# Natural token order in the DRAM scratch tensors, and 24 neighbouring output rows per partition

## The chip, the cores and the metric

One core of a Trainium2 chip runs the whole program in one launch. The metric is the device time of that core in microseconds; three runs of the kernel before gave 538.4, 539.89 and 541.03 us, median 539.89. The hardware profiler recorded one more execution.

## The reference

The inputs are q, k, v and an output gate of shape (4, 8, 768, 40) and two gates of shape (4, 8, 768). What is computed, shortened:

```python
# 1. recurrent attention, per batch and head, for t in 0..767
C = f * C + i * outer(v_t, k_t);  n = f * n + i * k_t      # f, i stabilised by a running maximum
y_t = sigmoid(o_t) * (C @ q_t) / max(|n . q_t|, 1)
x = y.transpose(0, 2, 1, 3).reshape(3072, 320)             # 3072 tokens: 4 batches x 768
# 2. mixture of experts, top 1 of 8
e = argmax(x @ w_gate); g = softmax(x @ w_gate)[e]
x = g * relu(x @ w1[e]) @ w2[e]                             # w1 320x1024, w2 1024x320
# 3. soft mixture, 32 slots, 4 for each of 8 experts
d = softmax(x @ phi, over tokens); slots = d.T @ x
slot_out = relu(slots @ w1b) @ w2b                          # by expert
out = softmax(x @ phi, over slots) @ slot_out               # (3072, 320) float32
```

## The kernel before

The kernel is written by hand for each engine: five instruction streams (SP issues most DMAs, then GpSimd, ScalarE, VectorE, TensorE), tied by semaphores. There is no scheduler; what stands first in a stream runs first.

Tokens are worked in tiles of 128, one token per partition. A natural token number is `t * 128 + p`, with tile `t` in 0..23 and partition `p`. The program has four stages.

1. Attention, 24 steps (about 0 to 168 us of the profile). Each step ends with a 128x320 tile `xs` of finished tokens, and SP's `store` (L385) writes it to the DRAM scratch tensor `x_tokens` (`x_dram`). Row `p * 24 + t` of that tensor gets token `(t, p)`, so the 128 rows of one store are 24 rows, or 30,720 bytes, apart.
2. Routing (about 168 to 196 us). VectorE finds each token's expert and its place among that expert's tokens. TensorE turns this round with 24 accumulating matmuls (L1411): for each of 31 slot tiles of 128 slots it gives, in PSUM, `t + 1` and `p` of the token in the slot (both 0 for a slot with no token). VectorE makes the row number from them: `slot_i` (L1071) for the gathers and `slot_row` (L1073) for the scatters, and later `pen` and `back_i` (L1091 to L1094), which send a slot with no token to a row of its own behind the 3072 real ones. `slots_known` (L1072) lets GpSimd start to gather. Meanwhile TensorE runs matmuls that compute nothing (`keep_warm`, L1258).
3. Hard experts, 31 slot tiles (196 to 485 us). GpSimd gathers the rows of each tile from `x_tokens` (`gather`, L618, recorded at L629). TensorE does both layers and the logits for the soft mixture. For each group of four tiles the exponentials of 32 slot logits per token are scattered by GpSimd, 128 bytes per token, to the DRAM scratch tensor `combine_slots` (`scatter`, L653, recorded at L657), by the same row numbers.
4. Soft experts and output (485 us to the end). Two rounds of `soft1`, `soft_transpose`, `soft2` on TensorE. When all scatters have landed, ScalarE's stream issues one DMA (L852) that reads the 3072 rows back to `ctok`, 24 following rows per partition: partition `p` gets rows `24 p` to `24 p + 23`. These are turned round, and 24 matmuls (L1637) make 24 output tiles in PSUM. VectorE (L1248) and ScalarE (L869) copy them by turns to `fin`, and SP stores them in five DMAs (L463) for tiles 0-2, 2-6, 6-12, 12-18, 18-24 (`OUT_PARTS`). Since row `24 p + t` holds natural token `t * 128 + p`, tile `t` of `fin` is 128 neighbouring rows of the output, one per partition.

In the listing below, `DM` is 320, `NT` 24, `P` 128, `TILES` 31.

Of the kernel before, what the change touches and what calls it, by code (L numbers as in the profile page):

```python
# [20 lines left out]
ALU = mybir.AluOpType  # L21
# [8 lines left out]
P = 128  # L30
# [16 lines left out]
def build(nc, i_gate, f_gate, qk_rows, kvo_rows, w_gate, phi, w_rows, v_rows, out):  # L47
    B, H, S = i_gate.shape
    DM, E = w_gate.shape
# [5 lines left out]
    NT = B * C  # L55
# [13 lines left out]
    x_dram = nc.dram_tensor("x_tokens", (P * NT, DM), F32).ap()  # L69
    c_dram = nc.dram_tensor("combine_slots", (P * NT + P * TILES, SLOTS), F32).ap()  # L70

    with ExitStack() as ctx:
        offset_of = {}

        def sb(name, shape, dt=F32):
            tensor = ctx.enter_context(nc.sbuf_tensor(name, shape, dt))
            offset_of[name] = nc.sbuf_base - int(np.prod(shape[1:])) * (2 if dt == BF16 else 4)
            return tensor
# [6 lines left out]
        def sem(name):  # L85
            return ctx.enter_context(nc.semaphore(name))
# [75 lines left out]
        xs = [sb(f"xs{n}", [P, DP]) for n in range(3)]  # L162
# [27 lines left out]
        slot_tok = sb("slot_tok", [P, TILES])  # L190
        slot_gate = sb("slot_gate", [P, TILES])
        slot_i = sb("slot_i", [P, TILES], I32)
        slot_row = sb("slot_row", [P, TILES])
# [3 lines left out]
        pen = sb("pen", [P, TILES])  # L197
# [58 lines left out]
        def dynamic(x):  # L256
            return not isinstance(x, int)
# [7 lines left out]
        def weights_loaded(n):  # L265

            return 16 + 48 * n
# [4 lines left out]
        def soft_base(e):  # L272
            return {0: W[:, 2 * WN:3 * WN], 1: W[:, 0:WN], 2: arena[0][:, :], 3: ys[:, 0:VN], 4: arena[1][:, :], 5: W[:, WN:2 * WN],
                    6: ys[:, VN:VN + V1N], 7: W[:, 0:WN]}[e]
# [7 lines left out]
        def soft_w2(e, a, z):  # L282

            if e < 6:
                return soft_base(e)[:, V1N + a:V1N + z]
            return soft_base(0 if e == 6 else 2)[:, a:z]
# [40 lines left out]
        x_stored = [sem(f"x_stored{n}") for n in range(3)]  # L327
# [21 lines left out]
        out_sem = sem("out_sem")  # L349
# [12 lines left out]
        def tile_of_step(i):  # L362
            c, b = ORDER[i]
            return b * C + c


        @block.sync
        def _(sp):
            sp.dma_start(gf[:, :], f_gate.rearrange("b h s -> (b h) s")).then_inc(gates_in, 16)
            sp.dma_start(gi[:, :], i_gate.rearrange("b h s -> (b h) s")).then_inc(gates_in, 16)  # L370

            def load(i):

                n = i % 3
                t = tile_of_step(i)
                if i >= 3:
                    sp.wait_ge(o_done, i - 2)
                sp.dma_start(qkT[n][0:QROWS].rearrange("p x n t -> p (x n t)"), qk_rows[t]).then_inc(qk_in[n], 16)
                if i >= 3:
                    sp.wait_ge(eo_ready, i - 2)  # L380
                    if i - 3 < STATES:
                        sp.wait_ge(c_done, i - 2)
                sp.dma_start(kvo[n], kvo_rows[t]).then_inc(kvo_in[n], 16)

            def store(i):  # L385
                sp.wait_ge(x_ready, i + 1)
                t = tile_of_step(i)
                dst = x_dram.rearrange("(p t) d -> p t d", t=NT)[:, t, :]
                sp.dma_start(dst, xs[i % 3][:, 0:DM]).then_inc(x_stored[i % 3], 16)

            def load_expert(e, slot, n, parts=(0, 1, 2)):

                if 0 in parts:
                    sp.wait_ge(weights_in, weights_loaded(n))
                base = slot * WN
                def expert(a, flat):
                    return (a[ds(e, 1)] if dynamic(e) else a[e:e + 1]).rearrange(flat)

                rows = expert(w_rows, "a p f -> (a p) f")
                for part_, (a, z) in enumerate(((0, 2 * F), (2 * F, W1N), (W1N, WN))):
                    if part_ in parts:
                        sp.dma_start(W[:, ds(base + a, z - a)], rows[:, a:z]).then_inc(weights_in, 16)

            def load_soft(e):
                sp.dma_start(soft_base(e)[:, 0:VN], v_rows[e]).then_inc(first_soft_in, 16)

            def load_soft_w1(e, a=0, z=V1N):
                sp.dma_start(soft_base(e)[:, a:z], v_rows[e][:, a:z]).then_inc(soft_w1_in, 16)  # L410

            def load_soft_w2(e):
                sp.dma_start(soft_w2(e, 0, W2N), v_rows[e][:, V1N:VN]).then_inc(soft_w2_in, 16)

            sp.sem_inc(weights_in, 16)
            for i in range(3):
                load(i)
            sp.dma_start(wg[:, 0:2, 0:E], w_gate[0:2 * P, :].rearrange("(k p) e -> p k e", p=P)).then_inc(small_in, 16)
            sp.dma_start(wg[0:KD[2][1], 2, 0:E], w_gate[2 * P:DM, :]).then_inc(small_in, 16)
            sp.dma_start(ph[:, 0:2, :], phi[0:2 * P, :].rearrange("(k p) e -> p k e", p=P)).then_inc(small_in, 16)  # L420
            sp.dma_start(ph[0:KD[2][1], 2, :], phi[2 * P:DM, :]).then_inc(small_in, 16)
            for i in range(3, NT):
                load(i)
                if i >= 4:
                    store(i - 4)
                if i % 2 == 0 and i <= 20:
                    e = (i - 4) // 6
                    load_expert(e, e, e, parts=((i - 4) // 2 % 3,))
            for i in range(NT - 4, NT):
                store(i)  # L430

            sp.wait_ge(routed, 1)
            for n in range(RING, E + RING):
                last = sp.value_load(tend_i[0:1, n - RING:n - RING + 1], min_val=0, max_val=TILES)
                sp.wait_ge(tiles_done, last + 1)
                if n < E:
                    load_expert(n, n % RING, n)
                elif n == E:
                    load_soft(0)
                    sp.wait_ge(g_done, (VN + GRP * DM - 1) // (GRP * DM))  # L440
                    load_soft(3)
                elif n == E + 1:
                    load_soft(1)
                    load_soft(2)
                    sp.wait_ge(g_done, (VN + V1N + GRP * DM - 1) // (GRP * DM))
                    load_soft_w1(6)
                else:
                    load_soft_w1(4)
                    load_soft_w1(5)
            load_soft_w2(4)  # L450
            load_soft_w2(5)

            sp.wait_ge(soft_h, 1)
            load_soft_w1(7, 0, F)
            sp.wait_ge(soft_h, 2)
            load_soft_w1(7, F, V1N)
            load_soft_w2(6)
            load_soft_w2(7)
            fin = ys[:, 0:NT * DM].rearrange("p (t d) -> p t d", d=DM)
            for a, z in OUT_PARTS:  # L460
                for n in range(2):
                    sp.wait_ge(f_copied[n], z // 2)
                sp.dma_start(out[a * P:z * P, :].rearrange("(t p) d -> p t d", p=P), fin[:, a:z, :]).then_inc(out_sem, 16)  # L463
            sp.wait_ge(out_sem, 16 * len(OUT_PARTS))


# [406 lines left out]
        def _(dve):  # L873
            v_ = nc.vector
            ch = Chain(dve, dve_chain)
# [117 lines left out]
            for i in range(NT + 2):  # L993
# [13 lines left out]
                if 1 <= i <= STATES:  # L1007
# [13 lines left out]
                                            op0=ALU.add, op1=ALU.mult))  # L1021
            ch.step(v_.tensor_reduce(pos[:, :], te(cmpb), AX.X, ALU.min))
            ch.step(v_.scalar_tensor_tensor(out=oh[:, :, :], in0=e_id, scalar=float(-E), in1=b8(pos[:, :]),
                                            op0=ALU.add, op1=ALU.is_equal))
# [41 lines left out]

            dve.wait_ge(r_slots, 1)
            tok = bank[5][:, 0:64].rearrange("p (a j) -> p a j", a=2)[:, :, 0:TILES]
            ch.step(v_.tensor_scalar(slot_tok[:, :], tok[:, 1, :], float(NT), None, ALU.mult))
            ch.step(v_.tensor_tensor(slot_tok[:, :], slot_tok[:, :], tok[:, 0, :], ALU.add))  # L1070
            ch.step(v_.tensor_scalar(slot_i[:, :], slot_tok[:, :], -1.0, 0.0, ALU.add, ALU.max))  # L1071
            dve.sem_inc(slots_known, 1)  # L1072
            v_.tensor_scalar(slot_row[:, :], slot_tok[:, :], -1.0, 0.0, ALU.add, ALU.max)  # L1073

            for n in range(3):
                ch.step(v_.tensor_copy(gate_part[:, n, :], gate[:, :]))
# [2 lines left out]
            for n in range(3):  # L1079
# [8 lines left out]
            ch.step(v_.tensor_copy(eot_i[0:1, :], eot[0:1, :]))  # L1088
            dve.sem_inc(routed, 1)

            ch.step(v_.tensor_scalar(pen[:, :], slot_tok[:, :], 1.0, -1.0, ALU.min, ALU.add))  # L1091
            ch.step(v_.tensor_tensor(back[:, :], pen[:, :], no_token[:, :], ALU.mult))
            ch.step(v_.scalar_tensor_tensor(out=back_i[:, :], in0=back[:, :], scalar=-1.0, in1=slot_row[:, :],
                                            op0=ALU.mult, op1=ALU.add))  # L1094
# [615 lines left out]
```

## Time and profile before

| what | value |
|---|---|
| median of 3 runs | 539.89 us |
| time of the profiled execution | 537.88 us |
| its span (first to last recorded instruction) | 536.1 us |
| TensorE busy | 91% of the span |
| GpSimd, VectorE, ScalarE busy | 61%, 54%, 37% |
| mean rate of all DMAs | 161 GB/s |
| output: first DMA issued, last copy ended, end of span | 522.8, 527.7, 536.1 us |

The profiled execution took 1.8 us more than its span, and 2.0 us less than the median. Busy shares are means over four stages with different limits, so a change in one stage has to be read in that stage: in the windows and the timeline, by what ends last there.

### The profile page before, as it was taken

To read this page: it belongs to the slowest core of one execution; us is meant where nothing else is said; L and a number is where in the kernel's file an instruction comes from. 1 tells how busy PE (TensorE), PEld (TensorE's weight loads), DVE (VectorE), ACT (ScalarE), POOL (GpSimd) and SP (SyncE) were. 2 spreads that over 40 slices of the span, in tenths; PEclk is the share of its full clock that TensorE was granted. 3 is DMA by queue.
4 is the path that set the end of the run, shared out by engine and by line. 5 is a ranking of instruction groups with operands and counts; after the bars stand their busy time and mean duration, and the time that the engine had idled before them with its cause. 6 is when DMAs were issued, how large, how long until landed. Compare 5 with 4: busy or idle time off the path is not lost.

```text
span 536.1 us, 11249 instructions
## 1 busy us (share of the span) xinstructions
PE 488.0 (91%) x3969; PEld 414.3 (77%) x3969; DVE 287.6 (54%) x591; ACT 196.4 (37%) x427; POOL 329.2 (61%) x301
## 2 busy tenths in 40 slices
PE   7879999999984298999999999999999999999982
PEld 6768888888772187998889898888988898886231
DVE  7887787777875957534334344344334344433023
ACT  2545454556642403233333334233332333331013
POOL 3877877878686056559898959697198424222100
PEclk9969999999996589999999999999999999999997
DMA  8168887987730033355271505060190373007918
GB/s 228 40 202 278 276 257 222 295 271 253 237 103 24 2 86 99 104 157 203 50 248 28 221 26 229 24 229 26 38 382 29 124 319 120 5 4 279 380 65 293
DMA packets 26114, 86.51 MB, mean 161 GB/s; under 512 B 4032, under 2 KB 14384, under 8 KB 22608
## 3 DMA queue, kind: packets, MB, share of 16 engines
q1 hardware_dynamic: 19264, 75.06, 40.6%
q0 software_dynamic: 2480, 5.59, 4.0%
q10 hardware_dynamic: 4320, 5.15, 2.7%
q8 instruction: 36, 0.59, 0.5%
q14 instruction: 14, 0.11, 0.1%
HBM read 72.67 MB, written 8.37 MB: 151 GB/s over the span
## 4 chain that ended last, share of the span: by engine, by line
PE 43%; POOL 19%; issue 17%; DVE 12%; DMA 6%; ACT 1%; POOLq 0%; DVEq 0%; ACTq 0%
DMA combine_slots<-gates,back_i 6%; PE bank L1453 5%; PE bank L1455 4%; PE bank L1454 4%; PE bank L1436 4%; DVE ys L954 4%; PE bank L1437 4%; PE bank L1438 4%; POOL hb L533 3%; PE bank L1258 3%; PE bank L1464 3%; POOL combine_slots L657 3%; PE bank L1319 3%; POOL W_low L612 2%; POOL W_high L645 2%
## 5 line engine op out<-in xcount | busy, mean ns | idle before, releaser
L1453 PE MATMUL bank<-W_high,h_high 128*128 x248 | 79.5, 321 | 0.7 <-DVE h_low L1177 0.7
L1454 PE MATMUL bank<-W_high,h_low 128*128 x248 | 76.6, 309 | 0.0
L1455 PE MATMUL bank<-W_low,h_high 128*128 x248 | 76.5, 309 | 0.0
L645 POOL TENSOR_TENSOR W_high<-W,ones 128x3072 fp32r<-128x3072 f32 (+1 forms) x12 | 58.6, 4886 | 28.1 <-PE bank L1455 28.1
L612 POOL TENSOR_TENSOR W_low<-W,W_high 128x3072 fp32r<-128x3072 f32 (+1 forms) x12 | 75.2, 6268 | 0.9
L945 DVE RECIPROCAL hb<-hb 128x320 f32<-128x320 f32 x24 | 51.7, 2152 | 30.2 <-POOL hb L533 30.2
L828 ACT ACTIVATE h_high<-bank 128x512 fp32r<-128x512 f32 x62 | 33.7, 595 | 88.0 <-PE bank L1464 80.9
L657 POOL DMA_INDIRECT combine_slots<-gates,back_i x31 | 29.8, 961 | 54.6 <-ACT gates L808 25.5
L1162 DVE TENSOR_SCALAR hb<-bank 128x512 f32<-128x512 f32 x31 | 21.4, 691 | 77.2 <-PE bank L1440 77.2
L1436 PE MATMUL bank<-W_high,x_high 128*128 x124 | 51.9, 419 | 1.5 <-DVE x_high L1157 1.4
L1437 PE MATMUL bank<-W_high,x_low 128*128 x124 | 48.6, 392 | 0.0
L1453 PEld LDWEIGHTS bank<-W_high,h_high 128*128 128x128 f32 x248 | 46.6, 188 | 2.4 <-issue 2.4
L1438 PE MATMUL bank<-W_low,x_high 128*128 x124 | 48.5, 391 | 0.0
L1177 DVE TENSOR_TENSOR h_low<-bank,h_high 128x512 fp32r<-128x512 f32 x62 | 39.9, 686 | 15.5 <-ACT h_high L828 14.4
L1302 PE MATMUL bank<-ys 128*128 128x123 f32 (+2 forms) x384 | 47.9, 280 | 0.0
L1302 PEld LDWEIGHTS bank<-ys 128*128 128x128 f32 x384 | 46.4, 198 | 0.6 <-issue 0.2
L1454 PEld LDWEIGHTS bank<-W_high,h_low 128*128 128x128 f32 x248 | 46.7, 188 | 0.0
L1455 PEld LDWEIGHTS bank<-W_low,h_high 128*128 128x128 f32 x248 | 46.6, 188 | 0.0
L629 POOL DMA_INDIRECT ys<-x_tokens,slot_i x29 | 31.7, 1092 | 23.3 <-DMA ys<-x_tokens,slot_i 17.8
L1103 DVE COPY yc<-pen 128x1 f32<-128x1 f32 x31 | 4.8, 154 | 66.9 <-PE bank L1455 62.9
L707 ACT ACTIVATE x_high<-bank 128x384 fp32r<-128x384 f32 x31 | 15.2, 491 | 57.5 <-PE bank L1319 55.9
L1284 PEld LDWEIGHTS bank<-ys 48*128 48x128 f32 x384 | 24.4, 193 | 12.3 <-issue 11.7
(272 smaller groups left out, 1073.2 us busy)
## 6 DMA issues: line engine op xcount, KB each, us to landing
W<-in_moe_w_w_dram SPq DMA_DIRECT2D x11, 1280.0 KB, 8.8
ys<-in_kvo_rows_dram SPq DMA_DIRECT2D x24, 484.0 KB, 5.2
ys<-in_qk_columns_dram SPq DMA_DIRECT2D x24, 448.0 KB, 4.9
W<-in_moe_w_w_dram SPq DMA_DIRECT2D x8, 1024.0 KB, 5.6
W<-in_moe_w_w_dram SPq DMA_DIRECT2D x2, 2560.0 KB, 9.5
xs<-ys ACTq DMA_DIRECT2D x29, 160.0 KB
W<-in_moe_w_w_dram SPq DMA_DIRECT2D x9, 512.0 KB, 5.9
x_tokens<-xs SPq DMA_DIRECT2D x24, 160.0 KB, 4.6
```

What stands on the lines that cost most here:

```text
L612: g.tensor_tensor(W_low[:, w], W[:, w], W_high[:, columns(e % 2, part_)].bitcast(F32), ALU.subtract).then_inc(w_split[part_], 1)
L645: g.tensor_tensor(W_high[:, columns(e % 2, part_)], w, ones[:, 0:1].broadcast_to(list(w.shape)), ALU.mult).then_inc(high_ready, 1)
L657: g.indirect_dma_start(c_dram, bass.IndirectOffsetOnAxis(ap=back_i[:, j:j + 1], axis=0), cexp[:, j, :], None).then_inc(c_stored[j % 2], 16)
L945: v_.reciprocal(eo[i % 3], eo[i % 3]).then_inc(recip_ready, 1)
L1177: v_.tensor_tensor(h_low[:, 4 * g:4 * g + 4, :], bank[2 + g][:, :].rearrange("p (k t) -> p k t", k=4), h_high[:, 4 * g:4 * g + 4, :].bitca ...
L1302: last = mm(bank[5][:, h * DA:z * DA], pr[i % 2][h % 2][:, h // 2, :], vt[i % 3][:, h:z, :].rearrange("p h d -> p (h d)"), start=True, sto ...
L1436: mm(dst, x_high[n][:, kk, :], high, start=(kk == 0), stop=False)
L1437: mm(dst, x_low[n][:, kk, :], high, start=False, stop=False)
L1438: mm(dst, x_high[n][:, kk, :], w1_at(W_low, slot, kk, half_, P), start=False, stop=False)
L1453: mm(dst, h_high[:, kk, :], high, start=(kk == 0), stop=False)
L1454: mm(dst, h_low[:, kk, :], high, start=False, stop=False)
L1455: last = mm(dst, h_high[:, kk, :], w2_at(W_low, slot, kk), start=False, stop=(kk == NF - 1))
```

## The change

Both scratch tensors get natural row numbers: token `(t, p)` is row `t * 128 + p`. One store of a tile now writes 128 following rows of `x_tokens`. The row number of a slot becomes `max(128 * (t + 1) - 128, 0) + p`, made in two VectorE instructions; `slot_row` is a copy of `slot_i`. The `pen` of a slot with no token is made from `min(slot_tok, 0) / 128`, which is -1 for such a slot and 0 for others, as it was before.

The read of `combine_slots` is not changed in the text, and so partition `p` now gets natural tokens `24 p` to `24 p + 23`. The output tile `u` then holds token `24 p + u` in partition `p`, and the DMA that stores tiles `a` to `z` writes `z - a` following rows of the output from each partition.

```diff
@@ SP, store(i)
-                dst = x_dram.rearrange("(p t) d -> p t d", t=NT)[:, t, :]
-                sp.dma_start(dst, xs[i % 3][:, 0:DM]).then_inc(x_stored[i % 3], 16)
+                sp.dma_start(x_dram[t * P:(t + 1) * P, :], xs[i % 3][:, 0:DM]).then_inc(x_stored[i % 3], 16)
@@ SP, output, for a, z in OUT_PARTS
-                sp.dma_start(out[a * P:z * P, :].rearrange("(t p) d -> p t d", p=P), fin[:, a:z, :]).then_inc(out_sem, 16)
+                sp.dma_start(out.rearrange("(p u) d -> p u d", u=NT)[:, a:z, :], fin[:, a:z, :]).then_inc(out_sem, 16)
@@ VectorE, row numbers
-            ch.step(v_.tensor_scalar(slot_tok[:, :], tok[:, 1, :], float(NT), None, ALU.mult))
-            ch.step(v_.tensor_tensor(slot_tok[:, :], slot_tok[:, :], tok[:, 0, :], ALU.add))
-            ch.step(v_.tensor_scalar(slot_i[:, :], slot_tok[:, :], -1.0, 0.0, ALU.add, ALU.max))
+            ch.step(v_.tensor_scalar(slot_tok[:, :], tok[:, 0, :], float(P), float(-P), ALU.mult, ALU.add))
+            ch.step(v_.scalar_tensor_tensor(out=slot_i[:, :], in0=slot_tok[:, :], scalar=0.0, in1=tok[:, 1, :],
+                                            op0=ALU.max, op1=ALU.add))
             dve.sem_inc(slots_known, 1)
-            v_.tensor_scalar(slot_row[:, :], slot_tok[:, :], -1.0, 0.0, ALU.add, ALU.max)
+            v_.tensor_copy(slot_row[:, :], slot_i[:, :])
...
-            ch.step(v_.tensor_scalar(pen[:, :], slot_tok[:, :], 1.0, -1.0, ALU.min, ALU.add))
+            ch.step(v_.tensor_scalar(pen[:, :], slot_tok[:, :], 0.0, 1.0 / P, ALU.min, ALU.mult))
```

The end of SP's stream before, from the last weight loads on; the names in it are the destination, here the output, and the source, and behind them the shape that the DMA carries, one partition dimension first:

```order
L410 DMA W<-in_moe_w_w_dram 128x1024
L410 DMA W<-in_moe_w_w_dram 128x1536
L413 DMA W<-in_moe_w_w_dram 128x2560
L413 DMA arena<-in_moe_w_w_dram 128x2560
L463 DMA out_dram<-ys 128x2x320
L463 DMA out_dram<-ys 128x4x320
L463 DMA out_dram<-ys 128x6x320 x3
```

The same place in the changed kernel, whose lines are one lower in number:

```order
L409 DMA W<-in_moe_w_w_dram 128x1024
L409 DMA W<-in_moe_w_w_dram 128x1536
L412 DMA W<-in_moe_w_w_dram 128x2560
L412 DMA arena<-in_moe_w_w_dram 128x2560
L462 DMA out_dram<-ys 128x640
L462 DMA out_dram<-ys 128x1280
L462 DMA out_dram<-ys 128x1920 x3
```

The five output DMAs stand where they stood. Each carries one run per partition of 640, 1280 or 1920 elements where it had 2, 4 or 6 runs of 320.

VectorE's stream at the row numbers, before; `bank` is the PSUM tile that holds `t + 1` and `p`:

```order
L1065 RECIPROCAL gate<-gate 128x24
L1069 TENSOR_SCALAR slot_tok<-bank 128x31
L1070 TENSOR_TENSOR slot_tok<-slot_tok,bank 128x31
L1071 TENSOR_SCALAR slot_i<-slot_tok 128x31
L1073 TENSOR_SCALAR slot_row<-slot_tok 128x31
L1076 CAST gate_part<-gate 128x24
```

The same place now:

```order
L1064 RECIPROCAL gate<-gate 128x24
L1068 TENSOR_SCALAR slot_tok<-bank 128x31
L1069 SCALAR_TENSOR_TENSOR slot_i<-slot_tok,bank 128x31
L1072 CAST slot_row<-slot_i 128x31
L1075 CAST gate_part<-gate 128x24
```

One instruction of VectorE ahead of `slots_known` is gone. On the other engines the number and the order of instructions are the same.

## Rows read from the trace of the kernel before

**Rows 1.** The page: busy time by engine, and the chain's shares.

```profile
PE 488.0 (91%) x3969; PEld 414.3 (77%) x3969; DVE 287.6 (54%) x591; ACT 196.4 (37%) x427; POOL 329.2 (61%) x301
...
PE 43%; POOL 19%; issue 17%; DVE 12%; DMA 6%; ACT 1%; POOLq 0%; DVEq 0%; ACTq 0%
```

**Rows 2.** Windows: from:to, length, busy us by engine, PEclk, DMA share, GB/s.

```profile
205.00:485.00 280.00, 279.27 (x1911) 250.61 (x1910) 117.98 (x275) 93.47 (x207) 185.47 (x74) 1.00 0.35 126
485.00:522.00 37.00, 33.64 (x343) 15.47 (x345) 9.48 (x31) 4.46 (x13) 5.37 (x9) 1.00 0.66 262
503.00:511.00 8.00, 8.00 (x100) 2.58 (x96) 0.00 (x0) 0.60 (x1) 0.00 (x0) 1.00 1.01 421
...
523.00:535.00 12.00, 3.77 (x32) 2.15 (x30) 4.74 (x11) 4.37 (x11) 0.00 (x0) 0.81 0.95 328
```

**Rows 3.** Timeline of SP, output DMAs: start us, us, line, what.

```profile
522.78 0.39 SPq L463 DMA_DIRECT2D out_dram<-ys  x1
523.64 0.39 SPq L463 DMA_DIRECT2D out_dram<-ys  x1
525.02 0.37 SPq L463 DMA_DIRECT2D out_dram<-ys  x1
526.39 0.37 SPq L463 DMA_DIRECT2D out_dram<-ys  x1
527.77 0.46 SPq L463 DMA_DIRECT2D out_dram<-ys  x1
```

**Rows 4.** The page: DMA packets by size and by queue.

```profile
DMA packets 26114, 86.51 MB, mean 161 GB/s; under 512 B 4032, under 2 KB 14384, under 8 KB 22608
...
q1 hardware_dynamic: 19264, 75.06, 40.6%
q0 software_dynamic: 2480, 5.59, 4.0%
```

**Rows 5.** DMA issues: what, queue, count, KB each, median us to landing.

```profile
W<-in_moe_w_w_dram SPq DMA_DIRECT2D x11, 1280.0 KB, 8.8
...
x_tokens<-xs SPq DMA_DIRECT2D x24, 160.0 KB, 4.6
...
gates<-combine_slots ACTq DMA_DIRECT2D x1, 384.0 KB, 10.2
```

**Rows 6.** Timeline at the row numbers, VectorE and GpSimd.

```profile
188.03 0.19 DVE L1070 TENSOR_TENSOR slot_tok<-slot_tok,bank 128x31 f32<-128x31 f32 x1
188.26 0.18 DVE L1071 TENSOR_SCALAR slot_i<-slot_tok 128x31 int32<-128x31 f32 x1
...
188.79 1.20 POOL L629 DMA_INDIRECT xs<-x_tokens,slot_i  x1 [19.36 <-DVEq L1072]
```

**Rows 7.** Timeline at the first hard expert's tile, TensorE and VectorE.

```profile
187.07 6.38 PE L1258 MATMUL bank<-ident 128*128 128x256 f32 x16
...
194.04 1.96 PE L1258 MATMUL bank<-ident 128*128 128x256 f32 x8
196.07 0.50 PE L1436 MATMUL bank<-W_high,x_high 128*128 x1
...
195.47 0.28 DVE L1157 TENSOR_TENSOR x_high<-bank,x_high 64x128 fp32r<-64x128 f32 x1
```

**Rows 8.** Timeline where the last scatter has landed.

```profile
497.72 0.60 ACT L848 ACTIVATE hb<-bank 128x512 f32<-128x512 f32 x1 [3.79 <-PE bank L1589]
...
501.88 0.35 ACTq L852 DMA_DIRECT2D gates<-combine_slots  x1
502.03 0.22 DVE L1234 COPY hs<-bank 128x64 f32<-128x64 f32 x1 [0.82 <-PE bank L1599]
...
502.61 0.46 PE L1608 MATMUL bank<-W,hs 128*32 128x320 f32 x2 [0.69 <-ACT hs L855]
```

**Rows 9.** Timeline: TensorE turns the combine weights round; the last store.

```profile
513.91 0.82 PE L1615 MATMUL bank<-ident,gates 128*128 128x128 f32 x6
...
168.24 0.32 SPq L389 DMA_DIRECT2D x_tokens<-xs  x1
```

## The prediction

> **What bounds the kernel now.** I read the busy times first, then the chain of waits, then windows by stage. TensorE is busy 91% of the span and leads the chain with 43% [rows 1], but that is a mean over stages. From 205 to 485 us it is busy 279.27 of 280 us [rows 2]: nothing that a gather, a scatter or a row number does there can shorten the run, and a DMA must be very late to lengthen it. From 485 to 522 us it is busy 33.64 of 37 us; the idle rest lies at a few hand-overs. The last stage is different. TensorE's part of it is over early, the last output DMA is issued at 527.77 us [rows 3], and the span ends at 536.1 us: over 8 us in which the core only drains DMAs. From 523 to 535 us the 16 DMA engines are busy 95% of the time at 328 GB/s [rows 2]. 12 us x 328 GB/s is 3.94 MB, and the output is 3072 x 1280 B = 3.93 MB, so this window is the output and nothing else. The end of the program is bound by the rate of these writes.
>
> How are they cut? The page counts 14,384 - 4,032 = 10,352 packets from 512 B to 2 KB [rows 4]. Rows of 1280 B give this number: 24 x 128 of the stores to the scratch tensor, 3072 of the output, 29 x 128 of the copies `xs<-ys`, and 496 left for the 31 scatters, 16 each. So every output row is a packet of its own. A packet takes 0.95 x 16 x 12 us / 3072 = 59.4 ns, which is 21.6 B/ns for one DMA engine. Just before, from 503 to 511 us, mostly weight rows of 10 KB are read (1280 KB over 128 partitions, [rows 5]): 421 GB/s at a share of 1.01 [rows 2], 26.05 B/ns for an engine, so 393 ns for 10,240 B. Bytes alone don't explain the output's time; something is paid per packet.
>
> **The change part by part.** The costs are measured on the profiled execution, 537.88 us for a span of 536.1 us.
>
> *Output DMAs.* The same five DMAs carry one run per partition, of 2560, 5120 and three times 7680 B: 5 x 128 = 640 packets for 3072. With a straight line through the two points (1280 B, 59.4 ns) and (10,240 B, 393 ns) a byte costs 333.6 / 8960 = 0.0372 ns and a packet 11.7 ns. That makes 107, 202 and 298 ns for the three sizes. Each of 16 engines has 8 packets of each DMA: 8 x (107 + 202 + 3 x 298) = 9.6 us, for 8 x 24 x 59.4 = 11.4 us now. That is 1.8 us less. But will the data be there? Bytes start about 0.9 us behind the first issue (11.4 us of work at a share near 1, ended at 535, began near 523.7, against 522.78 [rows 3]). The first DMA then runs 8 x 107 ns = 0.86 us, to 524.56; the second is issued at 523.64 and its bytes are ready at 524.56. So it is just in time. The second lasts 1.6 us, to 526.2, and the third is ready at 525.9; the fourth (ready 527.3, wanted 528.6) and fifth (ready 528.7, wanted 530.9) are early. A tenth of a microsecond for such gaps leaves **-1.7 us**. The bounds: if all bytes moved at 26.05 B/ns, 3.93 MB / 16 / 26.05 = 9.4 us, a gain of 2.0 us; if the rate belongs to writing and not to the packets' size, nothing. The two points differ in direction too, reads from DRAM against writes to it, and no row shows a large write. I take the line, since it is drawn through the nearest rows, and keep 0 and 2.0 as the ends.
>
> The Trainium skill speaks to this twice. Its page "DMA: Bandwidth & Descriptors", section "Why small descriptors are slow (HBM only)", names a fixed cost of about 3 cycles for a packet of 32-byte beats. As an estimate from that page, 43 beats for 40 would become 243 for 240, about 0.6 us less here rather than 1.7. Its page "HBM Reference", section "Specifications (TRN2)", gives a core's share as about 358 GB/s and says that a core streaming alone goes well above it. The trace agrees for reads, 421 GB/s [rows 2]; no run here shows it for large writes, and if the lower figure capped writes, nothing would be gained.
>
> *Row numbers.* One VectorE step goes: 188.26 - 188.03 = 0.23 us from the start of L1070 to that of L1071 [rows 6]. GpSimd's first gather waits for exactly this and starts up to 0.23 us sooner. What hides it is TensorE: 6.38 us of empty matmuls from 187.07 us, which wait for nothing from VectorE, then more from 194.04 to 196.00 us; the first real matmul starts at 196.07 us, when its last input has been ready since 195.47 + 0.28 = 195.75 us [rows 7]. So 0 to -0.07 us there; I take 0. Were the cover gone, the price of the whole edit would be the 0.23 us. The new instruction reads PSUM and writes integers as its neighbours of 0.18 to 0.19 us do; even at twice that it would stay inside the 0.25 us of slack. The new copy of `slot_row` and the new `pen` stand for instructions of the same size.
>
> *Stores to `x_tokens`.* Same count and size, 160 KB each, 4.6 us to landing [rows 5]. Their rows are now neighbours instead of 30,720 B apart. The last is issued at 168.24 us [rows 9], 20 us ahead of the first gather. They share the DMA engines with attention's loads, but hide behind that stage's work. 0, give or take 0.3 us.
>
> *Gathers.* Same packets; a tile's tokens come from rows closer together. TensorE's 279.27 of 280 us [rows 2] cover all but the first two. 0.
>
> *Scatters and their reading back.* The last scatter gates ScalarE's stream: it is free at 497.72 + 0.60 = 498.32, issues the read back at 501.88, and only then copies what `soft2` waits for; TensorE goes on at 502.61 [rows 8]. VectorE's half of that input is ready at 502.03 + 0.22 = 502.25. So a scatter that lands sooner gives at most about 0.3 us, and one that lands later by d costs d. The drawn inputs, put through the reference's routing, fill 28 of the 31 slot tiles; the last three scatters send only slots with no token, to the same rows as before. So 0, with -0.3 as its end. The read back, 10.2 us from 501.88 to 512.1 us [rows 5, 8], stays 1.8 us ahead of the transposes at 513.91 [rows 9], and its own 3072-byte runs don't change.
>
> The sum: -1.7 us on 537.88 us, 536.2 us for an execution like the profiled one. The median of the runs stands 2.0 us above that execution, so **538.2 us** for the median.
>
> **Rivals.**
>
> *The write rate is a rate of bytes.* Then 640 packets take as long as 3072 and the change moves the end by 0 to -0.6 us: 539.6 us. For it: no large write in the trace. Against it: writes at 21.6 B/ns and reads at 26.05 differ by 17%, and the packet's size is the plain difference between them.
>
> *Everything counts.* The tail gives 2.0 us, the last scatter 0.3, the routing 0.2, and neighbouring rows make DMAs of the attention stage a little quicker, 0.3: -2.8 us, 537.1 us. Against it: the covers named above.
>
> *Slower: large writes at a fixed pitch collide.* All runs of an output DMA now start 30,720 B apart, where neighbouring partitions wrote neighbouring rows. If DMA engines in step then meet in the same part of the memory, the rate of the writes falls. The slowest queue on the page sets a price: 5.59 MB in 4.0% of 16 x 536.1 us is 16.3 B/ns [rows 4], and 3.93 MB at this take 15.1 us for 11.4, +3.7 us: 543.6 us. It decides as soon as large writes fall below today's 21.6 B/ns. For it: the pitch is new at this size. Against it: the stores to `x_tokens` have had this very pitch, and land in 4.6 us among attention's loads.
>
> **How the numbers follow.** Forecast 0.62, byte rate 0.22, everything 0.08, collision 0.08. A difference under 0.5%, 2.7 us, can't be told from none in this kernel. The forecast is -1.7 and thus "same"; with the scatter of the runs (538.4 to 541.03) it can pass 2.7 us in one case of eight. Faster: half of "everything" and an eighth of the forecast with something for a stage that I hold covered, 0.15. Slower: the collision, 0.08. Same: 0.77. The likeliest time is 538.2 us. Range: the low end is 539.89 - 2.8 with 0.9 for the scatter of medians, 536.2; the high end is no gain and the same scatter, 540.8. The collision is left out.
>
> **What would show it.** Right: 26,114 - 2,432 = 23,682 packets on the page, 11,312 under 2 KB; the last output DMA issued as long after the first as now (5.0 us); after that issue about 6.6 us to the end of the span for 8.3; over 400 GB/s in windows of the output; from 205 to 485 us nothing moved. Byte rate: fewer packets, and still 350 GB/s. Collision: under 300 GB/s. The row numbers' 0.23 us would show as an earlier first gather with the first real matmul unmoved against `keep_warm`. The forecast is wrong if the span changes by more than 1 us ahead of the first output DMA.

## The result: 0.42% faster, and the profile after

The changed kernel took 536.55 us (median of 22 runs) and the kernel before, beside it, 539.15 us (22 runs). The ratio is 0.9958 with a 95% interval of 0.9939 to 0.9977: 2.3 us less, between 1.2 and 3.3. A second comparison on one chip, 12 runs against 24, gave 0.9963 (0.9935 to 0.999). The forecast was 1.7 us less and a median of 538.2 us. The ratio leaves out three of the 44 runs, slow ones of over 546 us; the medians hold them all. The median came 1.65 us below the forecast's: the kernel before has a median of 539.15 us over 22 runs for the 539.89 us of the three that the forecast started from (0.7 us), and the runs gave 2.6 us between the medians for 1.7 (0.9 us). The profiled execution took 536.3 us for 537.88, its span 534.5 us for 536.1.

The page first: DMA packets by size, and what the queues took (packets, MB, share of 16 engines).

```profile
span 534.5 us, 11248 instructions
...
DMA packets 23682, 86.51 MB, mean 162 GB/s; under 512 B 4032, under 2 KB 11312, under 8 KB 20176
...
q1 hardware_dynamic: 16832, 75.06, 40.0%
q0 software_dynamic: 2480, 5.59, 4.1%
```

Against [rows 4] 2432 packets are gone, and no byte: 3072 fewer below 2 KB, and 640 more between 2 and 8 KB. One instruction is gone too, VectorE's.

Windows of the changed kernel, columns as in [rows 2]. The row from 524 to 532 us has the output alone:

```profile
205.00:485.00 280.00, 279.26 (x1911) 250.42 (x1910) 117.60 (x275) 93.69 (x207) 182.74 (x74) 1.00 0.35 126
...
523.00:535.00 12.00, 3.79 (x32) 2.16 (x30) 4.76 (x11) 4.39 (x11) 0.00 (x0) 0.75 0.80 328
...
524.00:532.00 8.00, 2.79 (x26) 1.50 (x20) 3.76 (x9) 3.39 (x8) 0.00 (x0) 0.81 1.01 412
```

And the same stretch of the kernel before:

```profile
524.00:532.00 8.00, 2.77 (x26) 1.50 (x20) 3.74 (x9) 3.37 (x8) 0.00 (x0) 0.90 1.02 351
```

With the DMA engines full in both, 412 GB/s go out for 351. Over the whole output, 523 to 535 us, the same 328 GB/s x 12 us = 3.94 MB need 0.80 x 12 x 16 = 153.6 us of DMA engines' time for 0.95 x 12 x 16 = 182.4 us: 9.6 us each for 11.4. TensorE's row from 205 to 485 us did not move.

The output DMAs of the changed kernel, first and last (timeline of SP):

```profile
522.80 0.34 SPq L462 DMA_DIRECT2D out_dram<-ys  x1
...
527.79 0.33 SPq L462 DMA_DIRECT2D out_dram<-ys  x1
```

They are issued when they were [rows 3], to 0.02 us. From the first of them to the end of the span it is 534.5 - 522.80 = 11.7 us, for 13.3 us. So in these two profiles the whole difference, 1.6 us, lies behind the first output DMA.

### The profile page after: what moved, and what is told of

The parts are those of the page before. It is cut to its first block, busy times and chain, and to the rows that moved or that the text cites. A ratio compares the mean times of both kernels' runs of the same rounds, so it can differ in the third digit from the quotient of the medians.

```text
span 534.5 us, 11248 instructions
## 1 busy us (share of the span) xinstructions
PE 488.0 (91%) x3969; PEld 413.9 (77%) x3969; DVE 288.5 (54%) x590; ACT 196.9 (37%) x427; POOL 327.9 (61%) x301
## 4 chain that ended last, share of the span: by engine, by line
PE 59%; DVE 16%; POOL 11%; issue 10%; DMA 2%; ACT 1%; DVEq 0%; POOLq 0%; SPq 0%; ACTq 0%
PE bank L1452 7%; PE bank L1453 7%; PE bank L1454 7%; PE bank L1435 6%; PE bank L1436 5%; PE bank L1437 5%; PE bank L1463 5%; PE bank L1318 4%; DVE ys L953 4%; POOL hb L532 3%; PE bank L1439 3%; PE bank L1438 3%; PE bank L1588 2%; DVE ys L968 1%; POOL exp_rows L538 1%
## 5 line engine op out<-in xcount | busy, mean ns | idle before, releaser
L1176 DVE TENSOR_TENSOR h_low<-bank,h_high 128x512 fp32r<-128x512 f32 x62 | 40.0, 687 | 15.5 <-ACT h_high L827 13.9
L628 POOL DMA_INDIRECT ys<-x_tokens,slot_i x29 | 29.6, 1020 | 24.8 <-DMA ys<-x_tokens,slot_i 19.2
```

The source lines that it names most:

```text
L1176: v_.tensor_tensor(h_low[:, 4 * g:4 * g + 4, :], bank[2 + g][:, :].rearrange("p (k t) -> p k t", k=4), h_high[:, 4 * g:4 * g + 4, :].bitca ...
```

## The experiments

All kernels are the changed one with one more edit. Where no ratio is given, there was one profiled execution.

### small_out: the packets as before, the places in DRAM as changed

```diff
-            fin = ys[:, 0:NT * DM].rearrange("p (t d) -> p t d", d=DM)
+            fin = ys[:, 0:NT * DP].rearrange("p (t d) -> p t d", d=DP)[:, :, 0:DM]
...
-                s.activation(ys[:, t * DM:(t + 1) * DM], bank[t % 8][:, 0:DM], ACT.Copy, ...
+                s.activation(ys[:, t * DP:t * DP + DM], bank[t % 8][:, 0:DM], ACT.Copy, ...
```

VectorE's copies (L1247) likewise. `DP` is 384, so the rows of a partition no longer touch each other in SBUF.

> The changed kernel with one edit: the finished rows lie 384 instead of 320 elements apart in SBUF, so the output DMAs again carry 3072 packets of 1280 B, but to the new places in DRAM. Theory (packet size): the output window is 11.4 us long again, at 330 to 365 GB/s; the span ends 1.6 to 1.8 us later than in the changed kernel, 536.1 to 536.3 us, and the ratio to the kernel before is 1.000 but for the 0.2 us of routing. Rival (the new places in DRAM are better, or the ordered scratch rows sped the tail up): window of 9.5 us, over 400 GB/s, span 534.5 us, ratio 0.996.

Measured: ratio to the kernel before 0.9994 (0.9975 to 1.0013), median 537.56 us, where the changed kernel on the same chip had 536.18 us. The page has 26,114 packets again. The windows of small_out:

```profile
523.00:535.00 12.00, 3.11 (x28) 1.79 (x24) 4.08 (x9) 3.71 (x9) 0.00 (x0) 0.69 0.95 328
...
524.00:532.00 8.00, 2.11 (x20) 1.12 (x16) 3.08 (x7) 2.71 (x7) 0.00 (x0) 0.72 1.02 353
```

and its first output DMA:

```profile
522.12 0.39 SPq L462 DMA_DIRECT2D out_dram<-ys  x1
```

A share of 0.95 at 328 GB/s over the whole output is the kernel before's tail to the last digit, and 353 GB/s between 524 and 532 us stand for its 351, though the bytes go to the changed kernel's places. The fastest runs on this chip say the same: 537.06 us for the kernel before, 537.09 for small_out, 535.44 for the changed kernel. From the first output DMA to the end it is 535.4 - 522.12 = 13.3 us, for 11.7. So the size of the packets makes the 1.6 us, and the places and the scratch numbering make nothing of it. The span, 535.4 us, missed the expected 536.1 to 536.3: this execution came to its output 0.7 us earlier than the changed kernel's. It was ahead long before the output. The first matmul of the soft stage, in the changed kernel and then in small_out:

```profile
494.60 0.60 PE L1588 MATMUL bank<-W,s_T 128*4 128x512 f32 x2 [0.48 <-DVE s_T L1225]
```

```profile
493.99 0.60 PE L1588 MATMUL bank<-W,s_T 128*4 128x512 f32 x2 [0.47 <-DVE s_T L1225]
```

0.6 of the 0.7 us were won in the hard experts, where the edit changes nothing and both show TensorE busy 279.26 to 279.27 us of 280. What won them is not shown. A single execution can thus differ by this much, and a span alone is no evidence for 0.2 us.

### changed_again: the changed kernel on the same chip

> The changed kernel itself, on the same chip as the others. All theories: ratio 0.994 to 0.998 against the kernel before, output window at 400 GB/s or more. It is there to be set against small_out on one chip.

Measured: 0.9963 (0.9935 to 0.999), span 534.6 us, first output DMA at 522.94 us and 11.7 us from there to the end, as expected.

### half_rows: packets of 640 B

```diff
-            fin = ys[:, 0:NT * DM].rearrange("p (t d) -> p t d", d=DM)
+            fin = ys[:, 0:NT * DP].rearrange("p (t h d) -> p t h d", h=2, d=DP // 2)[:, :, :, 0:DM // 2]
...
-                sp.dma_start(out.rearrange("(p u) d -> p u d", u=NT)[:, a:z, :], fin[:, a:z, :]).then_inc(out_sem, 16)
+                sp.dma_start(out.rearrange("(p u) (h d) -> p u h d", u=NT, h=2)[:, a:z, :, :], fin[:, a:z, :, :]).then_inc(out_sem, 16)
```

The copies write two halves, with the same shape on both sides.

> The changed kernel, but each output row lies in two halves of 640 B in SBUF with a gap between, so the output is 6144 packets of 640 B. Theory (11.7 ns for a packet and 0.0372 ns for a byte): 35.5 ns a packet, 384 for each engine, 13.6 us of output, 288 GB/s, and the span ends 4.0 us later than in the changed kernel, near 538.5 us. Rival (a fixed share per 32-byte beats, 3 in 43 at 1280 B): 7 to 8% more than small_out at most, about 12 us. Rival (byte rate): no change from the changed kernel.

Measured: span 539.8 us. Windows of half_rows, the first with the whole output in it:

```profile
523.00:539.00 16.00, 3.92 (x32) 2.30 (x32) 4.89 (x11) 4.52 (x11) 0.00 (x0) 0.72 0.87 246
524.00:537.00 13.00, 2.92 (x26) 1.62 (x24) 3.90 (x9) 3.52 (x9) 0.00 (x0) 0.73 0.96 268
```

A packet took 0.87 x 16 x 16 us / 6144 = 36.2 ns, for 35.5 expected: the line holds below its two points as well. The beats rival, 12 us in all, is out: 384 x 36.2 ns = 13.9 us. But the end came 5.3 us later than in the changed kernel, not 4.0. SP's stream shows something new, the fourth and fifth DMA together and then the fifth alone:

```profile
526.55 4.89 SPq L462 DMA_DIRECT2D out_dram<-ys  x2
...
528.02 3.42 SPq L462 DMA_DIRECT2D out_dram<-ys  x1
```

The last issue began when its data was there, and took 3.42 us where 0.33 us are usual. With this many small packets the issuing itself was held back; how was not looked into. It does not explain the missing time, though. It was over at 531.44 us, and behind it the DMA engines were no busier than before:

```profile
532.00:538.00 6.00, 0.00 (x0) 0.00 (x0) 0.00 (x0) 0.00 (x0) 0.00 (x0) 0.50 0.95 270
```

The packets alone account for 4.3 us (13.9 for 9.6 us of each engine). A share of 0.95 to 0.96 all through the output, where the larger packets reach 1.01, is worth some 0.7 us more. Why the share is lower stays open.

### one_out: one DMA of 30,720-byte runs

```diff
-        OUT_PARTS = ((0, 2), (2, 6), (6, 12), (12, 18), (18, NT))
+        OUT_PARTS = ((0, NT),)
```

> The changed kernel with one output DMA for all 24 tiles, issued when the last copy has ended: 128 runs of 30,720 B. Theory (11.7 ns for a packet and 0.0372 ns for a byte): 8 x (11.7 + 1143) ns = 9.2 us of transfer, 425 GB/s, where the five DMAs took 9.5 us; so from the issue to the end of the span 0.9 + 9.2 + 1.3 = 11.4 us, and the span ends 4.7 us later than in the changed kernel, since the DMA starts 5 us later, near 539.2 us. Rival (writes are capped near the 355 GB/s of small ones once all cores' copies are quiet, and the five DMAs' 415 GB/s is a burst): 11.1 us of transfer.

Measured: span 541.0 us, one issue at 529.70 us. Windows of one_out:

```profile
529.00:541.00 12.00, 0.00 (x0) 0.00 (x0) 0.67 (x2) 0.30 (x1) 0.00 (x0) 0.63 0.77 328
531.00:539.00 8.00, 0.00 (x0) 0.00 (x0) 0.00 (x0) 0.00 (x0) 0.00 (x0) 0.58 1.00 430
```

0.77 x 12 x 16 us / 128 = 1155 ns a packet, and the line gives 11.7 + 1143 = 1155. 11.3 us from issue to end, for 11.4. Large writes went at 430 GB/s with nothing else running, so there was no cap near 355. The span is 1.8 us above what I expected, since this execution came to its first copy 1.9 us late: TensorE was busy 276.84 of the 280 us from 205 to 485. The edit doesn't touch that stage, and what held it there stays open.

### scratch_only: the numbering without the larger packets

```diff
-                    act.dma_start(ctok, c_dram[0:P * NT, :].rearrange("(p t) s -> p t s", t=NT)).then_inc(c_back, 16)
+                    act.dma_start(ctok, c_dram[0:P * NT, :].rearrange("(t p) s -> p t s", p=P)).then_inc(c_back, 16)
...
-                sp.dma_start(out.rearrange("(p u) d -> p u d", u=NT)[:, a:z, :], fin[:, a:z, :]).then_inc(out_sem, 16)
+                sp.dma_start(out[a * P:z * P, :].rearrange("(t p) d -> p t d", p=P), fin[:, a:z, :]).then_inc(out_sem, 16)
```

> The kernel before with only the scratch tensors' numbering and the row numbers changed: the combine rows are read back in 3072 runs of 128 B, so that the output tiles and their 1280-byte packets are as before. Theory: the numbering alone gives nothing but VectorE's step; the reading back needs 192 packets for each engine of 11.7 + 4.8 = 16.5 ns, 3.2 us where 8 x 126 ns = 1.0 us were, all beside the weight loads; it lands about 1 to 2 us later, near 513 to 514 us, where TensorE wants it at 513.9; the span ends between 536.1 and 537.5 us, and from first output DMA to the end 13.3 us. Rival (scattered rows near each other speed up scatters and their landing): the second soft stage starts earlier than 502.3 us, first output DMA before 522 us.

Measured: span 537.0 us, 13.3 us from the first output DMA (523.74 us) to the end. The chain of waits of scratch_only (start, us, what):

```profile
501.44 13.34 DMA gates<-combine_slots
514.78 0.04 issue
514.82 0.87 PE bank L1614 x6
```

The read back took 13.34 us for 10.1, as 128-byte runs, and landed at 514.78 us, later than the 513 to 514 expected, and TensorE waited for it with the transposes that started at 513.93 us in the changed kernel: 0.9 us lost, and 537.0 - 0.9 = 536.1 us is the span of the kernel before. TensorE's hard experts were as before (279.27 us of 280). So the numbering alone gives nothing; it pays only because the one unchanged read of 24 following rows then puts neighbouring tokens in a partition. It also shows that the other way, natural output tiles from natural scratch rows, cost 0.9 us in this execution.

### dve3: VectorE's third step put back

```diff
-            ch.step(v_.scalar_tensor_tensor(out=slot_i[:, :], in0=slot_tok[:, :], scalar=0.0, in1=tok[:, 1, :],
-                                            op0=ALU.max, op1=ALU.add))
+            ch.step(v_.tensor_scalar(back[:, :], slot_tok[:, :], 0.0, None, ALU.max))
+            ch.step(v_.tensor_tensor(slot_i[:, :], back[:, :], tok[:, 1, :], ALU.add))
```

> The changed kernel with one more chained VectorE instruction ahead of the first gather, as many as before. Theory A (VectorE's own queue gates the first expert's matmul, which follows x_high by 0.3 us in both profiles): the first matmul on W_high moves 0.2 to 0.25 us later than in the changed kernel against the end of the routing matmuls (195.78 - 187.19 = 8.59 us there, so 8.8 us); the hard experts end 0.2 us later; the first output DMA is not moved, since a weight load gates the second soft round near 506.9 us: span within 0.1 us of 534.5. Rival B (the empty matmuls cover the step, as predicted): the first matmul does not move. Rival C: the 0.2 us goes through to the end, span 534.7 us.

Measured: TensorE in the timeline of dve3, the last routing matmuls, the last empty ones and the first expert's:

```profile
186.51 0.50 PE L1410 MATMUL bank<-token_hot,rowhot 128*128 128x64 bf16 x6 [0.48 <-DVE rowhot L1057]
...
192.73 1.96 PE L1257 MATMUL bank<-ident 128*128 128x256 f32 x8
195.77 0.50 PE L1435 MATMUL bank<-W_high,x_high 128*128 x1 [1.08 <-DVE x_high L1156]
```

The same of the changed kernel:

```profile
193.25 1.96 PE L1257 MATMUL bank<-ident 128*128 128x256 f32 x8
195.78 0.50 PE L1435 MATMUL bank<-W_high,x_high 128*128 x1 [0.57 <-DVE x_high L1156]
```

From the end of the routing matmuls to the first expert's matmul it is 8.76 us in dve3, 8.59 us in the changed kernel (from 187.19) and 8.81 us in the one before. VectorE's last instruction ahead of it, in the changed kernel and then in dve3:

```profile
195.19 0.28 DVE L1156 TENSOR_TENSOR x_high<-bank,x_high 64x128 fp32r<-64x128 f32 x1
```

```profile
195.14 0.28 DVE L1156 TENSOR_TENSOR x_high<-bank,x_high 64x128 fp32r<-64x128 f32 x1
```

It ends 0.31 and 0.35 us before TensorE starts. The empty matmuls ended 1.1 us (dve3) and 0.6 us (changed) ahead of it, and the row names VectorE as what TensorE waited for. So the step was not covered: theory A, and rival B is out. scratch_only, which has the short routing, has empty matmuls as long as the kernel before (6.37 us for 6.38), and yet its first expert starts as in the changed kernel, 8.59 us behind the routing matmuls (187.23) and 0.31 us behind VectorE (195.51):

```profile
187.05 6.37 PE L1257 MATMUL bank<-ident 128*128 128x256 f32 x16
...
195.82 0.49 PE L1435 MATMUL bank<-W_high,x_high 128*128 x1
```

All eight traces with two steps have 8.58 to 8.60 us there, and the two with three steps 8.76 and 8.81. How far the 0.17 us travel is another matter. Theory A had the hard experts end 0.2 us later. They did not: the first matmul of the soft stage came at 494.37 us in dve3 and at 494.60 in the changed kernel, which is 307.36 and 307.41 us behind the routing matmuls. So the step's cost was lost inside the hard experts, among differences of single executions that are larger than it. dve3's first output DMA went out at 522.81 us and its span is 534.5 us, the same as the changed kernel's. Theory A forecast that, but its reason is not shown by it, since the 0.2 us were gone before they could reach the weight load. The wait for that load is there:

```profile
506.97 0.59 PE L1588 MATMUL bank<-arena,s_T 128*4 128x512 f32 x1 [0.31 <-DMA W<-in_moe_w_w_dram]
```

### later_read: the scatter's gate moved

```diff
-                if q == 0:
-                    for n in range(2):
-                        act.wait_ge(c_stored[n], 16 * ((TILES + 1 - n) // 2))
-                    act.dma_start(ctok, c_dram[0:P * NT, :].rearrange("(p t) s -> p t s", t=NT)).then_inc(c_back, 16)
                 act.wait_ge(hs_clear, q + 1)
...
                              ACT.Copy).then_inc(hs_ready, 1)
+                if q == 0:
+                    for n in range(2):
+                        act.wait_ge(c_stored[n], 16 * ((TILES + 1 - n) // 2))
+                    act.dma_start(ctok, c_dram[0:P * NT, :].rearrange("(p t) s -> p t s", t=NT)).then_inc(c_back, 16)
```

> The changed kernel with ScalarE's wait for the last scatter and the reading back put behind the copy that soft2 waits for. Theory (two gates in the soft stage: the last scatter's landing, then the weights of expert 7): soft2 starts 0.2 to 0.3 us earlier, at 502.0 to 502.1 us against the changed kernel's 502.34, and TensorE then waits for the weights near 506.9 us; first output DMA at 522.8, span 534.5 us. Rival (the weights land when they are wanted by chance only): all of it moves 0.3 us earlier, span 534.2 us.

Measured: span 534.4 us, first output DMA at 522.78 us. The chain of later_read:

```profile
500.31 6.58 DMA W<-in_moe_w_w_dram
506.89 0.04 issue
506.94 5.71 PE bank L1588 x48
```

ScalarE made its copy at 500.93 us for 502.06, and `soft2` began at 502.10 us for the changed kernel's 502.34, with the first soft matmul at 494.58 us for 494.60. TensorE then waited for the first-layer weights of expert 7, which landed at 506.9 us. So the 0.24 us were won and lost again, as the theory said. The changed kernel and dve3 have this wait too. The kernel before has none, and not because the weights and TensorE came level: SP's DMA of these weights took 4.9 us to land there and 6.6 us in the changed kernel, as the traces of the two have it, the kernel before first:

```profile
L410 SPq DMA_DIRECT2D W<-in_moe_w_w_dram x1: 328/328/328, 500.5 to 500.5; - x1
...
DMA to landing us min/median/max: 4.9/4.9/4.9
```

```profile
L409 SPq DMA_DIRECT2D W<-in_moe_w_w_dram x1: 327/327/327, 500.3 to 500.3; - x1
...
DMA to landing us min/median/max: 6.6/6.6/6.6
```

That is 505.4 us, 1.5 us before TensorE wanted them at 506.94, and 506.9 us. In the kernels here with an unchanged order of loads this DMA took 4.9 us (the kernel before) and 5.7 to 6.8 us (the eight with the new numbering). Whether this comes from the numbering or from chance is not shown. In small_out the chain shows no wait for weights:

```profile
495.96 5.25 DMA combine_slots<-gates,back_i
501.20 0.02 issue
501.22 0.35 ACTq L851
...
501.95 4.51 PE bank L1607 x64
506.46 1.70 PE bank L1588 x13
```

There the last scatter landed at 501.20 us, `soft2` started at 501.95, and the second round at 506.28 us, 0.7 us ahead of the changed kernel. SP issues the load when TensorE has ended its first soft round. That was 0.6 us earlier in this execution, at 499.72 us, and with 5.8 us to landing the weights were there at 505.5. So this gate is not at a fixed time: it opens 4.9 to 6.8 us after TensorE's first round. A TensorE that comes earlier to the soft stage as a whole moves it along; what is won between the first round and the second waits there when the landing is slow.

### later_read_w2: both gates moved

The edit of later_read, and with it:

```diff
             load_soft_w2(4)
-            load_soft_w2(5)
...
             load_soft_w1(7, F, V1N)
+            load_soft_w2(5)
             load_soft_w2(6)
             load_soft_w2(7)
```

> The last one, and the second-layer weights of expert 5 loaded behind the first-layer weights of expert 7 instead of ahead of them. Theory: both gates of the soft stage are gone; expert 7's weights land before 505 us, TensorE runs through from 502.0 us, the first output DMA is at 522.2 to 522.5 us, the span is 534.0 us and the ratio to the kernel before 0.994 to 0.996. Rival: the weights moved back are late for the second soft2, or the read back is late for the transposes at 513.9 us, and the gain is lost or the span ends 0.5 to 2 us later.

Measured: 0.999 (0.9957 to 1.0023), span 535.2 us: the rival. The chain of later_read_w2:

```profile
500.94 14.36 DMA arena<-in_moe_w_w_dram
515.30 0.14 issue
515.44 4.55 PE bank L1607 x64
```

The first gate was open: ScalarE's first instruction of the second round came at 508.68 us, for 509.87 in later_read (0.7 of these 1.2 us this execution was ahead already at its first soft matmul, 493.89 us for 494.58). But the last load in the row, expert 7's second-layer weights, now stood behind expert 5's and landed at 515.30 us, and the second `soft2` began 0.7 us later than in the kernel before (515.44 us for 514.73). The DMA engines have little room here: in the kernel before their share is 1.01, 1.02, 0.90 and 1.01 in the four windows of 5 us from 490 to 510 us, which suggests that the order of the loads mostly chooses who waits.

## Why the prediction was right, point by point

**Output DMAs, -1.7 us.** Right in mechanism and size. The line drawn through two sizes held at three more places, to 2%: 36.2 ns at 640 B (35.5 by the line), 153.6 us of all engines' time for the mixed packets of the changed kernel (16 x 9.62 = 153.9), 1155 ns at 30,720 B (1155). All three are writes, so the worry that the two points differed in direction is gone. So is another one: the window behind the 10,240-byte point also held the reading back of `combine_slots` in 3072-byte runs (501.88 to 512.1 us), which the prediction passed over. The page "DMA: Bandwidth & Descriptors" of the Trainium skill, section "Why small descriptors are slow (HBM only)", has about 3 cycles a packet, by which, in the prediction's estimate, 0.6 us would have been gained. The profiles gained 1.6 us, and half_rows puts about 12 ns a packet there, so the trace does not agree and the measurement decides. The Trainium skill's page "HBM Reference", section "Specifications (TRN2)", says that a core streaming alone goes above its share of 358 GB/s; by one_out, 430 GB/s, the trace agrees, for writes too.

**The data would be there just in time.** Right: the share is 1.01 from 524 to 532 us.

**Row numbers, covered.** Wrong in the step, without harm to the sum. The prediction took 195.75 us, the end of VectorE's instruction, against 196.07 us, the start of TensorE's, for 0.25 us of slack behind the empty matmuls. But TensorE starts 0.31 to 0.35 us behind that instruction in all ten traces, whether the empty matmuls ended 1.1 us earlier (dve3) or ran as long as in the kernel before (scratch_only). That was the time of the hand-over, not slack. The first gather did start 0.2 us sooner (1.33 us behind the routing matmuls for 1.53), and the first real matmul moved with it (8.59 us for 8.81), where the prediction had it unmoved. The step was worth 0.17 to 0.22 us at the first expert's matmul. By the first soft matmul that can no longer be told from the differences of single executions, so the 0 in the sum was harmless for a reason that the prediction did not have.

**Scatters, 0 to -0.3 us.** The value 0 was right for the end, and that was luck in part. `soft2` began 0.27 us sooner in the changed kernel (502.34 us for 502.61), nearly the whole of the bound. But TensorE then waited 0.28 us for the weights of expert 7, which had landed 1.5 us early in the kernel before, so that nothing in its trace warned of them. The two cancel to the 0.02 us by which the first output DMA moved.

**Stores, gathers.** The stores land in 4.4 us for 4.6, and the routing matmuls end at 187.19 us for 187.26, within the 0.3 us allowed. The hard experts are unmoved, 279.26 of 280 us. The experiments have 279.26 or 279.27 us there too, all but one_out. This busy time hides differences of 0.6 us in when the stage ends, as small_out shows.

**The collision at a fixed pitch.** Out, by 412 GB/s at that pitch.

**What stays open.** The runs say 2.3 us (1.2 to 3.3), the profiles 1.6. On one chip the median of small_out is 1.4 us above the changed kernel's, and 0.7 us below the kernel before's, whose interval includes no difference. The fastest runs on that chip differ by 1.6 us, just the tail; those of the 22 and 22 runs by 2.3 (538.05 and 535.71 us). The routing step and the wait for weights could give such a rest in executions where the weights land early, as in the kernel before; that is argued, not shown. It is also open why this load took 4.9 us in one trace and up to 6.8 in others, and what put two executions 0.6 to 0.7 us ahead in the hard experts (small_out, later_read_w2).

## What to carry to other kernels

Where a program ends in a drain of DMAs, read its window: a share of 1 with fewer GB/s than in another window of the same trace is a sign that small packets cost something each, and two such windows give a line from which the gain can be worked out before anything is built. A permutation that is free elsewhere (row numbers of a scratch tensor) can be used to make the runs of the last store long. An instruction that ended 0.3 us before its consumer started was not covered here: look how long that gap is where nothing else holds the consumer. A gain ahead of a stage that waits for DMAs is not a gain until those DMAs have been looked at too, also where the trace shows them early. And before a difference of 0.2 us between two single executions is put down to a stage, compare when the two entered it.

## What the runs showed of the hardware

A packet between SBUF and DRAM cost about 12 ns of its DMA engine and 0.037 ns a byte: writes of 640 B (36.2 ns), 1280 B (59.4) and 30,720 B (1155), and reads of mostly 10,240 B (393), lie on one line to 2%. Issuing can be held back by DMAs of many packets: with 640-byte ones SP's last issue took 3.42 us for 0.33. From the end of a VectorE instruction to the start of the matmul that waited for it 0.31 to 0.35 us passed. One and the same 768 KB weight load took 4.9 to 6.8 us to land in kernels that issue the same loads in the same order.
